# The order of matmuls in a three-pass float32 product, and the endings of two stages

**Profiler page.** How to read it: one execution, slowest core, us unless ns; L and a number is a source line. 1 busy time by engine, 2 the same in 40 slices (tenths; PEclk the granted TensorE clock), 3 DMA queues, 4 the chain that set the end, 5 groups by cost and what they waited for, 6 DMA issues and landing times.

```text
span 844.8 us, 17516 instructions
## 1 busy us (share of the span) xinstructions
PE 809.7 (96%) x5514; PEld 702.7 (83%) x5515; DVE 409.6 (48%) x765; ACT 303.5 (36%) x661; POOL 455.1 (54%) x481
## 2 busy tenths in 40 slices
PE   6999997699999999999999999999999999999995
PEld 5888885578888888888789898989889989898985
DVE  4898997654655465465352332333333333243221
ACT  4677674022433223422233232223223223223221
POOL 6999996398888667866554223114214123213222
PEclk9999998699999999999999999999999999999998
DMA  7889983477775456644440002002002001000000
GB/s 173 222 204 222 226 215 93 109 223 213 211 217 177 141 149 202 197 160 149 127 151 26 1 1 76 1 0 76 1 1 75 0 0 57 18 0 26 12 1 38
DMA packets 108455, 88.51 MB, mean 105 GB/s; under 512 B 66368, under 2 KB 80192, under 8 KB 108416
## 3 DMA queue, kind: packets, MB, share of 16 engines
q10 hardware_dynamic: 23040, 41.95, 16.4%
q1 hardware_dynamic: 81936, 34.67, 15.8%
q0 software_dynamic: 3440, 11.38, 4.0%
HBM read 72.87 MB, written 15.10 MB: 104 GB/s over the span
## 4 chain that ended last, share of the span: by engine, by line
PE 89%; DVE 6%; issue 2%; ACT 1%; POOL 1%; DMA 0%; SPq 0%; DVEq 0%; ACTq 0%; POOLq 0%
PE tp L1395 13%; PE tp L1397 12%; PE tp L1396 12%; PE pt L1397 5%; PE pt L1396 5%; PE pt L1395 5%; PE xo L1395 5%; PE xo L1397 5%; PE xo L1396 5%; PE sc L1396 3%; PE sc L1397 3%; PE sc L1395 3%; PE pt L1439 2%; PE sc L1217 2%; PE xo L1277 1%
## 5 line engine op out<-in xcount | busy, mean ns | idle before, releaser
L647 POOL TENSOR_TENSOR act_s<-act_f,act_s 128x384 fp32r<-128x384 f32 x96 | 97.5, 1019 | 278.8 <-ACT act_s L859 278.7
L524 POOL TENSOR_TENSOR wts<-stage,wts 128x512 fp32r<-128x512 f32 x144 | 185.2, 1307 | 63.7 <-ACT wts L736 62.3
L736 ACT CAST wts<-stage 128x512 fp32r<-128x512 f32 x144 | 88.8, 621 | 195.0 <-DMA stage<-in_moe_w 91.6
L857 ACT ACTIVATE clamped<-clamped,mhalf 128x384 f32<-128x384 f32 x96 | 59.2, 617 | 199.1 <-DVE clamped L1163 199.1
L1395 PE MATMUL tp<-x2T,wts 128*128 128x384 f32 x384 | 130.7, 340 | 0.0
L1397 PE MATMUL tp<-x2T,wts 128*128 128x384 f32 x384 | 128.9, 336 | 0.0
L1396 PE MATMUL tp<-x2T,wts 128*128 128x384 f32 x384 | 128.7, 335 | 0.0
L1163 DVE TENSOR_SCALAR clamped<-tp 128x384 f32<-128x384 f32 x96 | 53.5, 558 | 149.4 <-PE tp L1397 149.4
L1167 DVE SCALAR_TENSOR_TENSOR act_f<-tp,clamped 128x384 f32<-128x384 f32 x96 | 53.5, 557 | 66.3 <-ACT clamped L857 66.3
L1397 PE MATMUL pt<-wts,act_s 128*128 128x512 f32 x192 | 75.3, 392 | 0.0
L1396 PE MATMUL pt<-wts,act_s 128*128 128x512 f32 x192 | 75.1, 391 | 0.0
(11 more groups left out here) (207 smaller groups left out, 1470.2 us busy)
## 6 DMA issues: line engine op xcount, KB each, us to landing
stage<-in_moe_w ACTq DMA_DIRECT2D x128, 256.0 KB, 3.1
y_rows<-xg SPq DMA_DIRECT2D x21, 260.0 KB, 3.3
x<-y_rows SPq DMA_DIRECT2D x6, 780.0 KB, 4.3
qn<-in_q SPq DMA_DIRECT2D x32, 144.0 KB, 4.2
kn<-in_k SPq DMA_DIRECT2D x32, 144.0 KB, 4.4
v<-in_v SPq DMA_DIRECT2D x16, 288.0 KB
x_nat<-xb SPq DMA_DIRECT2D x16, 288.0 KB, 3.7
stage<-in_moe_w_in ACTq DMA_DIRECT2D x16, 256.0 KB, 2.9
```

The source lines that it names most:

```text
L524: pool.tensor_tensor(wts[:, par, 1, cols], stage[:, n % STG, :], wts[:, par, 0, cols], ALU.subtract).then_inc(lo_done, 1)
L647: pool.tensor_tensor(act_s[f % 4][:, 1, :], act_f[f % 4][:], act_s[f % 4][:, 0, :], ALU.subtract).then_inc(act_lo, 1)
L736: act.copy(wts[:, par, 0, n * CH:(n + 1) * CH], stage[:, n % STG, :]).then_inc(hi_done, 1)
L857: act.activation(clamped[f % 2][:], clamped[f % 2][:], ACT.Square, bias=mhalf[:], scale=0.5).then_inc(square_done, 1)
```

**Starting point.**

- median of 3 runs: 847.65 us (845.5 to 848.95)
- profiled execution: 846.69 us, span 844.8 us
- TensorE matmul busy: 809.7 us, 96%, 5514 instructions
- TensorE weight load busy: 702.7 us, 83%, 5515 instructions
- VectorE / ScalarE / GpSimd busy: 409.6 / 303.5 / 455.1 us
- granted TensorE clock, mean: 0.984
- chain that ended last: PE 89%, DVE 6%, issue 2%

**Task.**

```python
batch, n_heads, seq, head_dim = (4, 8, 576, 64)
out_up = np.repeat(sm_attn(q_d, k_d, v_d), 4, axis=2)      # q_d, k_d, v_d: means over 4 tokens
scores = np.where(np.abs(pos[:, None] - pos[None, :]) < 4, scale * q @ k.T, -1e9)
x = (out_up + softmax(scores) @ v)                         # 2304 tokens x 512
...
expert_idx = np.argmax(x @ w_gate, axis=1)                 # 8 experts
for e in range(E):
    out[mask] = gate_w[mask, None] * (np.maximum(xe @ w1[e], 0.0) @ w2[e])    # 512 -> 1024 -> 512
...
h = x @ w_in                                               # 512 -> 2048
g = np.where(h >= 1, h, np.where(h <= -1, 0.0, (h + 1) ** 2 / 4))
return g @ w_out                                           # 2048 -> 512
```

**Patch.** Three edits. In every three the order becomes high-high, high-low, low-high, so that the first two matmuls have the same stationary part. At the end of attention, the last pair's pooled matmuls move between the two halves of its local ones, and the last batch's logits are transposed between the two halves of the last rows. In the last group of the feed-forward layer, steps 12 to 15 of the output are held back: tiles 0 and 1 are finished over all four steps first, tile 2 after them; and SyncE waits for the stores in place of GpSimd.

```diff
@@ -471,6 +471,7 @@
             sp.wait_ge(x2T_full, KD * g)
             sp.wait_ge(tok_taken, g)
             load_group(g)
+        sp.wait_ge(rows_stored, 16 * GT * GROUPS)
 
 
     @block.gpsimd
@@ -666,7 +667,6 @@
             for par in range(2):
                 group(2 * i + par, par)
         scatter_rows(GROUPS - 1, 1)
-        pool.wait_ge(rows_stored, 16 * GT * GROUPS)
 
 
     @block.scalar
@@ -1259,10 +1259,12 @@
                     e = pe.transpose(tr[(2, 0)[kc]][0:GH, c * P:(c + 1) * P], pool_prob[par][:, c, kc * GH:(kc + 1) * GH], ident[:])
                 e.then_inc(pp_full, 1)
 
-        def local_values(m, par, k2):
+        def local_values(m, par, k2, last=False):
             pe.wait_ge(v_loaded[par], 64 * (k2 + 1))
             for t in range(NB):
                 h = t // FIRST
+                if last and t == FIRST:
+                    pooled_values(m, par)
                 if t == 0:
                     pe.wait_ge(turned_dve, 2 * m + 1)
                 elif t == LB:
@@ -1307,6 +1309,9 @@
             if last:
                 gate_logits(m, j)
             for h in range(2):
+                if last and h == 1:
+                    pe.wait_ge(lg_done, 1)
+                    turn_logits(B - 1)
                 pe.wait_ge(xo_evac, 2 * m + h + 1)
                 if ahead:
                     pe.wait_ge(tp_evac, 3 * m + 10 + h)
@@ -1338,8 +1343,10 @@
                 for h in range(2):
                     local_scores(m + 2, i % 2, h)
                 pooled_scores(m + 2, i % 2)
-            local_values(m, i % 2, half_batches + i // 2)
-            pooled_values(m, i % 2)
+            last = isinstance(m, int) and m == N_PAIRS - 1
+            local_values(m, i % 2, half_batches + i // 2, last)
+            if not last:
+                pooled_values(m, i % 2)
 
         def first_pair():
             turn_qk(0, 0, 0)
@@ -1367,8 +1374,6 @@
         for i in range(1, 4):
             pair(4 * (B - 1) + i, i, 2 * (B - 1), i < 2)
         turn_rows(N_PAIRS - 1, PAIRS - 1, True)
-        pe.wait_ge(lg_done, 1)
-        turn_logits(B - 1)
 
 
         pe.wait_ge(tables_const, 14)
@@ -1393,8 +1398,8 @@
         def three(o, stationary, moving, start, stop):
 
             pe.matmul(o, stationary(0), moving(0), start=start, stop=False)
-            pe.matmul(o, stationary(1), moving(0), start=False, stop=False)
-            return pe.matmul(o, stationary(0), moving(1), start=False, stop=stop)
+            pe.matmul(o, stationary(0), moving(1), start=False, stop=False)
+            return pe.matmul(o, stationary(1), moving(0), start=False, stop=stop)
 
         def weights_of(s):
             c = pe.value_load(slot_cs[0:1, bass.ds(s, 1)], min_val=0, max_val=E - 1)
@@ -1512,7 +1517,7 @@
                 if f < KFF:
                     hidden2(g, par, f)
                     hidden2(g, par, f + 1)
-                if f >= 2 and not (last and f >= KFF):
+                if f >= 2 and not (last and f >= KFF - 2):
                     rows(g, f - 2)
                     rows(g, f - 1)
                 if not last and 8 <= f < 8 + 2 * KD:
@@ -1523,10 +1528,10 @@
             group(2 * i + 1, 1, False)
             group(2 * i + 2, 0, False)
         group(GROUPS - 1, 1, True)
-        rows(GROUPS - 1, KFF - 2, (0, 1))
-        rows(GROUPS - 1, KFF - 1, (0,))
-        rows(GROUPS - 1, KFF - 2, (2,))
-        rows(GROUPS - 1, KFF - 1, (1, 2))
+        for f in range(KFF - 4, KFF):
+            rows(GROUPS - 1, f, (0, 1))
+        for f in range(KFF - 4, KFF):
+            rows(GROUPS - 1, f, (2,))
 
 
 _INS = ["q", "k", "v", "moe_w_gate", "moe_w1", "moe_w2", "moe2_w_in", "moe2_w_out"]
```

**Predicted.** The prediction took TensorE to bound the kernel, busy 809.7 us of the 844.8 us span. It summed 847.65 - 1.6 (end of attention) - 1.3 (last group) - 0.5 (wait on SyncE) = 844.2 us, range 840.3 to 846.8.

**Outcome.** The edit hardly moved the run time (-0.43%).

| | before | after |
|---|---|---|
| median | 847.65 us (8 runs, 845.5 to 849.49) | 843.86 us (8 runs, 842.79 to 844.84) |
| ratio, 95% interval | | 0.9957 [0.9945, 0.9969] |
| profiled execution | 846.69 us, span 844.8 us | 844.84 us, span 842.9 us |
| TensorE matmul busy, instructions | 809.7 us, 5514 | 809.7 us, 5514 |
| weight load busy, instructions | 702.7 us, 5515 | 702.4 us, 5515 |

The time fell by 3.8 us, 0.43%; the interval of the ratio allows 2.6 to 4.7 us. A repeat on another occasion gave 0.9959. The profiled execution of the changed kernel is its slowest run, so the two spans differ by only 1.9 us; the stages have to be compared one by one. In the kernel after, the three stands on lines 1400 to 1402.

The account below looks back on a forecast made before the run.

Parts of the forecast that it names:

- its three terms: Gains forecast at the end of attention (1.6 us), in the last group (1.3 us) and from the wait on SyncE (0.5 us).
- The order inside the three: In every three of matmuls: a repeated stationary tile spares no time, as each matmul keeps its weight load; 0 us.
- The end of attention: Last pair and last batch: pooled matmuls placed earlier and logits turned earlier, 1.6 us in all reaching the end.
- The step that failed: End of attention: pooled matmuls before the last 16 local ones, so the pooled copy no longer stands behind those; 0.9 us.
- The second term: End of attention: last batch's logits turned after three of six row transposes, half of 1.45 us, 0.7 us gained.
- The order of the last group: Feed-forward end: tile 2's scatter can follow its own copy by 0.13 us, at 836.89 us; 1.3 us less.
- The feared stall of TensorE: Last group: late low parts stall TensorE, restarting at lower clock; with an attention-ending stall about 852.2 us; slower given 0.03.
- The wait on SyncE: Kernel's end: waiting for the stores on SyncE instead of GpSimd may shorten the closing microseconds, say 0.5 us.

**Why the prediction held, and which of its sizes were off.**

**The outcome.** 844.2 us was forecast, 3.4 us less than before; 843.86 us was measured, 3.8 us less, ratio 0.9957. The main cause, about half of it, is the place of the last wait. GpSimd ends with a DRAIN of 3.58 us. Before, it waited for the last store to land and drained afterwards, from 841.0 to 844.6 us; now SyncE waits, and the 3.58 us count from the end of GpSimd's last scatter. With only this wait moved the kernel took 844.97 us against 846.93 us, ratio 0.9981 [0.9971, 0.9992], and the stretch from the start of the last copy to the end of the span fell from 8.6 to 6.8 us. The forecast gave this edit 0.5 us, so its total was close by luck: the sizes of its three terms were all wrong, and the errors cancelled.

**The order inside the three, forecast at 0 us: nothing else was seen.** The argument was that matmuls with the same stationary operand one behind another still show one weight load each. With the new order alone the kernel took 847.39 us against 846.93 us, ratio 1.0003 [0.9994, 1.0012], so a gain above 0.5 us is ruled out; with the new endings and the old order it took 843.2 us, beside 843.46 us with both new. The loads stayed at 5515, and each 188 ns load fits under the 0.23 us of the 512-column matmul ahead of it. Under the 384-column matmuls, 0.17 us apart, it does not quite fit, and there too the new order left the 0.17 us as it was. The Trainium skill describes the overlap, in TensorE: Matmul & The Clock Gate, section Step-by-step: what each phase is for: "So *next* tile's weights load while *this* tile's matmul runs." The traces agree: each load of the last tile starts with the matmul ahead of it. The Trainium skill, same page, section Back-to-back issue gap, gives about 131 ns a matmul in a sustained stream with 512 columns; here it was 230 ns at a granted clock of 1.00, and the measurement decides. Nearer is the section's isolated formula, columns / 2.4 + 2.5, by which an estimate is 216 ns.

**The end of attention, forecast at 1.6 us: about twice too much.** The step that failed took 0.9 us, a rough share of the 0.69 and 0.52 us of the matmuls ahead of the pooled copy, as free once they were reordered. ScalarE casts two weight chunks ahead of that copy, 1.04 us on the chain, and they end at nearly the same time as the matmuls did. Moving the pooled matmuls brought the copy 0.2 us forward where TensorE had waited for VectorE among them, and not at all where it had not. The second term, 0.7 us for turning the logits after three row transposes, measured 0.4 to 0.6 us; in three of the four traces with the new order the logits' own sum on VectorE then ends last, 0.14 us before the transposes of the logits start. From the first row transposes of the last pair to the last copy of logits it was 7.95 us in the mean of four traces with the old order and 7.18 us in the mean of four with the new one, so the whole edit is worth about 0.8 us. TensorE's granted clock differs between these traces too; where it was nearly alike, the difference is 0.4 to 0.8 us. Alone it took 846.23 us against 846.93 us, ratio 0.9994 [0.9985, 1.0003]: by the timed runs no change is possible as well.

**The order of the last group, forecast at 1.3 us: about half.** The direction was right, and so was the mechanism, that the last tile's scatter no longer stands behind another scatter. The size came from 0.13 us between the end of the copies and the start of the next scatter, but that was the scatter of the tile before, whose own copy had ended 0.8 us earlier, at 836.09 us; the copy that ended at 836.76 us did not release it. When GpSimd waits for a copy, the scatter starts 0.8 us after its end: 833.93 to 834.75 us and 837.32 to 838.14 us in the changed kernel. The gain is 2.00 - 1.40 = 0.6 us, and the same 1.40 us was seen with this edit alone (846.47 us against 846.93 us, ratio 0.9996 [0.9986, 1.0006], which by itself shows no change). The feared stall of TensorE, for which a time of 852.2 us had been named without a working, did not come: the low part of the last step was ready at 831.99 us and its first matmul started at 832.46 us.

**The wait on SyncE, forecast at 0.5 us: far too little.** It is worth 1.9 us. Before, the span went on for 5.7 us after the last scatter's instruction, and the forecast did not look at what filled it: 1.8 us of transfer and wait, then 3.6 us of DRAIN and the closing semaphores. Now it goes on for 3.8 us.

**The sum.** By the traces the wait gives 1.9 us, the order of the tiles 0.6 us and the end of attention about 0.8 us: 3.3 us, inside the 2.6 to 4.7 us that the ratio allows. The forecast of 3.4 us was close because two terms that were too large, by 0.8 and 0.7 us, made up for one that was too small by 1.4 us. In the repeat of the changed kernel the span was 841.3 us, 3.5 us less: 2.4 us of it after the start of the last copy and about 1.1 us in the end of attention (8.15 less 7.00), where TensorE's clock was 1.00 and not 0.59 as before, so that a part of the 1.1 us may be the clock. The rest up to the measured 3.8 us is not attributed.

**What to carry to other kernels.**

Look at what each engine does after its last instruction. A wait for the last transfer belongs on an engine that closes quickly, as SyncE did here in 7 ns, when the engine that issued the transfer closes slowly, as GpSimd did in 3.58 us. Before a gap between a releaser and the released instruction is used as a latency, check by tile or buffer that this instruction really waited for that releaser; two that only stand next to each other in time show a gap that says nothing. Putting equal stationary operands next to each other bought nothing measurable here, where every matmul kept its own load and the loads ran beside the matmuls.

**What the runs showed that was not expected.**

- The closing DRAIN went on for 3.58 us after GpSimd's last instruction. On ScalarE it took 0.47 us, all of it beside the last copy and ended with it, and on SyncE 7 ns when it came after the wait (129 ns where SyncE had reached it early). With the wait moved alone, GpSimd's was entered at 836.9 us, before the last scatter ran, and lasted 5.38 us: to 842.3 us, 3.6 us after the scatter's instruction and 1.9 us after the landing. Whether the 3.58 us depend on indirect transfers having run on GpSimd, no run shows.
- An indirect scatter that waited for a copy started 0.8 us after the copy's end; one behind another scatter started 0.30 us after the end of the former.
- The stretch from the first three of the experts to the last copy, to which the endings add no matmul and from which they take none, varied between the profiled executions by 2.0 us: 671.16 us before, 672.58 us after, 670.83 us with the wait alone, 671.84 us with the last group alone, 672.80 us with the end of attention alone. Part of it is short idle times of TensorE that no releaser explains, at other places in each execution; in the experts' second product the page of the profile counts 1.3 us of them before and 2.4 us after. They are why two single spans can't settle a change of this size. The new order shows no gain in it: 672.35 us with the order inside the three alone, and 671.31 us for the endings with the old three beside 671.37 us for the changed kernel again.
